# Attention and two mixtures of experts on one core: gate rounds in three shares, and another order of products in the first token pair

**Trace summary.** One profiled execution on the slowest core, in us unless ns is written; L12 is line 12 of the kernel. 1 busy time (PEld: TensorE's weight loads), 2 busy tenths in 40 slices (PEclk: granted clock), 3 DMA queues, 4 the chain that ended last, 5 costly groups with the idle time before them and its releaser, 6 DMA issues.

```text
span 974.4 us, 25643 instructions
## 1 busy us (share of the span) xinstructions
PE 950.7 (98%) x9740; PEld 891.5 (91%) x9740; DVE 727.9 (75%) x2023; ACT 563.2 (58%) x1370; POOL 616.9 (63%) x563
## 2 busy tenths in 40 slices
PE   6999999899999999999999999999999999999998
PEld 4778665599999999999999999999999999999998
DVE  6777756488886787678767876787678767876775
ACT  5777623445576666556655665566556655665542
POOL 5555420245877497749774977497749784978453
PEclk9999999999999999999999999999999999999999
DMA  5788779602002200220022002200220022001111
GB/s 205 249 292 294 265 286 401 248 2 88 1 2 88 87 1 2 88 88 2 1 88 87 2 1 88 88 2 1 87 88 2 1 87 88 1 1 44 44 45 65
DMA packets 36953, 87.70 MB, mean 90 GB/s; under 512 B 3041, under 2 KB 3041, under 8 KB 36833
## 3 DMA queue, kind: packets, MB, share of 16 engines
q1 hardware_dynamic: 36832, 86.07, 24.3%
HBM read 81.35 MB, written 4.72 MB: 88 GB/s over the span
## 4 chain that ended last, share of the span: by engine, by line
PE 85%; DVE 7%; ACT 4%; issue 3%; DMA 1%; SPq 0%; POOL 0%; DVEq 0%; ACTq 0%; POOLq 0%
PE bank L974 22%; PE bank L976 21%; PE bank L978 21%; PE bank L934 7%; PE bank L862 2%; PE bank L652 2%; ACT scores L1039 2%; PE bank L700 1%; PE bank L917 1%; PE bank L641 1%; DMA raw<-big_w_in 1%; DVE acc L1572 1%; PE bank L685 1%; DVE s_sum L1500 1%; DVE s_sum L1488 1%
## 5 line engine op out<-in xcount | busy, mean ns | idle before, releaser
L569 POOL TENSOR_TENSOR s_split<-s_sum,s_split 128x512 fp32r<-128x512 f32 x288 | 367.7, 1296 | 190.2 <-ACT s_split L1123 187.5
L1572 DVE SCALAR_TENSOR_TENSOR acc<-bank,gate_now,acc 128x256 f32<-128x256 f32 x441 | 222.5, 515 | 147.6 <-PE bank L978 146.8
L1123 ACT ACTIVATE s_split<-s_sum 128x512 fp32r<-128x512 f32 x288 | 181.5, 632 | 253.8 <-DVE s_sum L1483 138.3
L974 PE MATMUL bank<-t_split,s_split 128*128 128x256 f32 x1008 | 281.0, 279 | 3.2 <-DVE acc L1572 3.0
L976 PE MATMUL bank<-t_split,s_split 128*128 128x256 f32 x1008 | 279.0, 277 | 0.0
L978 PE MATMUL bank<-t_split,s_split 128*128 128x256 f32 x1008 | 279.0, 277 | 0.0
L974 PEld LDWEIGHTS bank<-t_split,s_split 128*128 128x128 f32 x1008 | 189.3, 188 | 7.9 <-DVE acc L1572 4.2
L978 PEld LDWEIGHTS bank<-t_split,s_split 128*128 128x128 f32 x1008 | 189.7, 188 | 0.0
L976 PEld LDWEIGHTS bank<-t_split,s_split 128*128 128x128 f32 x1008 | 189.3, 188 | 0.0
L974 PE MATMUL bank<-t_split,a 128*128 128x256 f32 x576 | 161.0, 279 | 0.3 <-DVE acc L1566 0.3
L976 PE MATMUL bank<-t_split,a 128*128 128x256 f32 x576 | 159.6, 277 | 0.0
(11 more groups left out here) (224 smaller groups left out, 1972.0 us busy)
## 6 DMA issues: line engine op xcount, KB each, us to landing
raw<-big_w_in SPq DMA_DIRECT2D x14, 2048.0 KB, 8.2
mid_raw<-slot_w_in SPq DMA_DIRECT2D x8, 1024.0 KB, 8.7
early_raw<-slot_w_in SPq DMA_DIRECT2D x8, 1024.0 KB, 9.9
ring_raw<-slot_w_in SPq DMA_DIRECT2D x7, 1024.0 KB, 6.0
late_raw<-slot_w_in SPq DMA_DIRECT2D x6, 1024.0 KB, 9.4
q_ring<-q_tiles SPq DMA_DIRECT2D x18, 256.0 KB, 5.7
k_ring<-k_tiles SPq DMA_DIRECT2D x18, 256.0 KB, 5.3
out_rows<-acc SPq DMA_DIRECT2D x18, 256.0 KB, 2.0
```

The lines of the kernel that those rows point to most:

```text
L569: pool.tensor_tensor(s_split[:, i, 1, :, :], s_sum[:, i, :, :], s_split[:, i, 0, :, :].bitcast(F32), ALU.subtract)\
L974: pe.matmul(to, left[:, 0, f, :], t_place(parity, k, 0)[:, f, :], start=(f == 0 and k in FRESH), stop=False, skip_group_check=k not in FRESH)
L1123: act.activation(s_split[:, i, 0, :, :], s_sum[:, i, :, :], ACT.Copy).then_inc(s_hi_ready, 1)
L1572: done = dve.scalar_tensor_tensor(out=to, in0=got, scalar=gate, in1=to, op0=ALU.mult, op1=ALU.add)
```

**Old kernel.**

| what | value |
|---|---|
| median of 3 runs | 977.72 us (976.59 to 979.8) |
| the profiled execution, its own time | 976.18 us |
| its span | 974.4 us |
| TensorE matmuls busy | 950.7 us, 98% |
| VectorE busy | 727.9 us, 75% |
| ScalarE busy | 563.2 us, 58% |
| GpSimd busy | 616.9 us, 63% |
| granted TensorE clock, 190 to 312 us | 1.00 |

**Task.**

```python
def _moe2_ref(x, w_gate, w1, w2):        # x 2304x512, 8 experts, F 1024
    logits = x @ w_gate
    logits = logits - logits.max()
    P = np.exp(logits)
    for _ in range(8):
        P /= P.sum(1, keepdims=True) + 1e-09
        P /= P.sum(0, keepdims=True) + 1e-09
        P *= N / E
    out = np.zeros((N, D), dtype=np.float32)
    for e in range(E):
        h = np.maximum(x @ w1[e], 0.0)
        out += P[:, e:e + 1] * (h @ w2[e])
    return out
```

**Patch.** In the first pair the products go in the order A11, A12, A22, S1, S2, S4, S3. The third writes bank 7, and the other banks follow from that. The next pair's hidden layer, and VectorE's sums for it, come one product later (`HIDDEN_LATE` is 3 in place of 2). The share of the maximum moves from the fifth product of the first pair to the first of the second, the exponential on ScalarE ahead of the copies of the sums, and the first row sums to the third product of the second pair. The rounds get other places, at least four products apart, and VectorE does each in shares: the reciprocal of the column sums ahead of an add, the scaling by it behind the add and the sums of the next pair, the row sums and their reciprocals behind the next product, the division by them and the new column sums behind the one after. The reciprocals go to SBUF and no longer to PSUM.

```diff
...
     GATE_TILE_PAIR = TP - 2
     DOUBLE = (B11, B21, T1)
     PHASE = 112
-    GATES_AT, MAX_AT, SHARE_AT, EXP_AT = (0, 1), (0, 2), (0, 4), (1, 0)
-    ROUND_AT = [(1, 4), (2, 1), (2, 4), (3, 2), (4, 0), (5, 0), (6, 0), (7, 0)]
-    assert all(k in FRESH for _, k in [GATES_AT, MAX_AT, SHARE_AT, EXP_AT] + ROUND_AT)
+    GATES_AT, MAX_AT, SHARE_AT, ROWS_AT_FIRST = (0, 1), (0, 2), (1, 0), (1, 2)
+    ROUND_AT = [(2, 0), (2, 4), (3, 2), (4, 0), (4, 4), (5, 2), (6, 0), (7, 0)]
+    assert all(k in FRESH for _, k in [GATES_AT, MAX_AT, SHARE_AT] + ROUND_AT)
+    ROWS_SLOTS = [PRODUCTS * p + k for p, k in [ROWS_AT_FIRST]] + [PRODUCTS * p + k + 1 for p, k in ROUND_AT[:-1]]
+    assert all(b - a >= 3 for a, b in zip(ROWS_SLOTS, [PRODUCTS * p + k for p, k in ROUND_AT]))
     assert len(ROUND_AT) == SINKHORN_ROUNDS
     UNSCALED = ROUND_AT[-1][0]
     assert ROUND_AT[-1][1] == 0
...
     SCALED_IN = {(0, 7): (0, 4), (1, 0): (4, 7), (1, 1): (7, 10), (1, 2): (10, 12), (1, 3): (12, 14)}
     assert max(b for _, b in SCALED_IN.values()) == 2 * UNSCALED
-    def bank_of(p, at):
-
-        return (PRODUCTS * p + at) % 3
-
-    def products_of(p):
-
-
-        return (A11, A22, S1, S2, A12, S4, S3) if p == TP - 1 else range(PRODUCTS)
+    def bank_of(p, at, first):
+
+        return (0, 1, 7, 2, 0, 2, 0)[at] if first and p == 0 else (PRODUCTS * p + at) % 3
+
+    def products_of(p, first):
+
+
+        if first and p == 0:
+            return (A11, A12, A22, S1, S2, S4, S3)
+        return (A11, A22, S1, S2, A12, S4, S3) if p == TP - 1 else (A11, A12, S1, S2, A22, S4, S3)
+
+    HIDDEN_LATE = 3
     with ExitStack() as ctx:
         def sem(name):
...
                     pe.matmul(to[:, 2 * P:2 * P + 1], ones[0:1, :], one_stat[0:1, 1:2], start=True, stop=True)
                 if (p, k) in ROUND_AT:
                     pe.wait_ge(gate_vec, 5 + ROUND_AT.index((p, k)))
-                    pe.matmul(to[:, 2 * P:2 * P + GATES], ones[:, :], gate_stat[:, 0:GATES], start=True, stop=True)
+                    pe.matmul(to[:, 2 * P:2 * P + GATES], ones[:, :], gate_stat[:, 0, :], start=True, stop=True)
             def product(e, p, at, k, parity, first):
                 n, slot = TP * e + p, (parity + p) % 2
                 if not first or PRODUCTS * p + at >= 3:
-                    pe.wait_ge(added, PRODUCTS * n + at - 2)
+                    pe.wait_ge(added, PRODUCTS * n + at - (1 if first and p == 0 and at > 4 else 2))
                 if first:
                     gate_step(p, at)
                 if p == 0:
...
                     i = (S1, S2, S4, S3).index(k)
                     pe.wait_ge(s_lo_ready, 4 * n + i + 1)
                     left = s_split[:, i, :, :, :]
-                to = bank[bank_of(p, at)][:, 0:HD2]
+                to = bank[bank_of(p, at, first)][:, 0:HD2]
                 for f in range(HF):
                     pe.matmul(to, left[:, 0, f, :], t_place(parity, k, 0)[:, f, :], start=(f == 0 and k in FRESH), stop=False,
                               skip_group_check=k not in FRESH)
...
                 for p in range(TP):
                     ahead = not (last and p == TP - 1)
                     e1, p1, parity1, n1, before = next_pair(e, p, parity, first)
-                    for at, k in enumerate(products_of(p)):
-                        if ahead and at == (2 if first and p == 0 else 0):
+                    for at, k in enumerate(products_of(p, first)):
+                        if ahead and at == (HIDDEN_LATE if first and p == 0 else 0):
                             for s in range(2):
                                 hidden(e1, p1, parity1, s, n1, before)
                         if not last and (p, at) == (G_TILE_PAIR, 3):
...
                 act.wait_ge(s_sum_ready, 8 * n + 4 + (1, 2, 4, 3)[i])
                 if before:
-                    act.wait_ge(product_ready, PRODUCTS * (n - 1) + (S1, S2, S4, S3)[i] + 1)
+                    act.wait_ge(product_ready, PRODUCTS * (n - 1) + products_of((n - 1) % TP, n == 1).index((S1, S2, S4, S3)[i]) + 1)
                 act.activation(s_split[:, i, 0, :, :], s_sum[:, i, :, :], ACT.Copy).then_inc(s_hi_ready, 1)
...
                     if not last and p == W2_TILE_PAIR + 1:
                         weight_hi(e + 1, 1 - parity, T1, w2_rows)
                     relu_halves(n1, (parity1 + p1) % 2, 1, before)
+                    if first and p == SHARE_AT[0]:
+
+                        act.wait_ge(gate_vec, 4)
+                        act.wait_ge(eps_ready, 2)
+                        act.activation(gates[:, 0:TILES, 0:GATES], gates[:, 0:TILES, 0:GATES], ACT.Exp, bias=one_stat[:, 2:3])\
+                           .then_inc(gate_act, 1)
                     if not first and p == 0:
                         weight_hi(e, parity, T3, w2_rows)
                     if crunch:
...
                     if crunch:
                         weight_hi(e + 1, parity1, T2, w2_rows)
                     sum_hi(n1, 1, before)
-                    if first and p == SHARE_AT[0]:
-
-                        act.wait_ge(gate_vec, 4)
-                        act.wait_ge(eps_ready, 2)
-                        act.activation(gates[:, 0:TILES, 0:GATES], gates[:, 0:TILES, 0:GATES], ACT.Exp, bias=one_stat[:, 2:3])\
-                           .then_inc(gate_act, 1)
                     scale_acc(scaled[1:2])
                     if not last and STACK_TILE_PAIR <= p < STACK_TILE_PAIR + GROUPS:
                         g_hi(e + 1, 1 - parity, p - STACK_TILE_PAIR)
...
             kept = gates[:, 0:TILES, 0:GATES]
-            def rows_then_columns(small):
-
-                link(dve.tensor_reduce(row_stat[:, :], gates[:, 0:TILES, :], AX.X, ALU.add))
-                inv = small[:, 2 * P + 2 * GATES:2 * P + 2 * GATES + TILES]
-                link(dve.reciprocal(inv, row_stat[:, :]))
-                link(dve.tensor_tensor(kept, kept, inv.unsqueeze(2).to_broadcast([P, TILES, GATES]), ALU.mult))
-                dve.tensor_reduce(gate_stat[:, 0:GATES], gates[:, :, 0:GATES].rearrange("p t g -> p g t"), AX.X, ALU.add)\
-                   .then_inc(gate_vec, 1)
-
             def gate_step(p, k):
-                small = bank[bank_of(p, k)]
+                small = bank[bank_of(p, k, True)]
                 if (p, k) == GATES_AT:
                     link(dve.tensor_copy(kept, small[:, 2 * P:2 * P + TILES * GATES].rearrange("p (t g) -> p t g", t=TILES)))
                     dve.tensor_reduce(one_stat[:, 0:1], kept, AX.XY, ALU.max).then_inc(gate_vec, 1)
...
                     dve.tensor_reduce(one_stat[0:1, 1:2], small[0:1, 2 * P:3 * P], AX.X, ALU.max).then_inc(gate_vec, 1)
                 if (p, k) == SHARE_AT:
                     dve.tensor_scalar(one_stat[:, 2:3], small[:, 2 * P:2 * P + 1], -1.0, None, ALU.mult).then_inc(gate_vec, 1)
-                if (p, k) == EXP_AT:
-                    dve.wait_ge(gate_act, 1)
-                    rows_then_columns(small)
                 if (p, k) in ROUND_AT:
-                    inv = small[:, 2 * P + GATES:2 * P + 2 * GATES]
-                    link(dve.reciprocal(inv, small[:, 2 * P:2 * P + GATES]))
-                    scaled = dve.scalar_tensor_tensor(out=kept, in0=kept, scalar=float(N) / EXPERTS,
-                                                      in1=inv.unsqueeze(1).to_broadcast([P, TILES, GATES]), op0=ALU.mult, op1=ALU.mult)
-                    if (p, k) == ROUND_AT[-1]:
-                        scaled.then_inc(gate_vec, 1)
-                        dve.wait_ge(gate_vec, 5 + SINKHORN_ROUNDS)
-                    else:
-                        link(scaled)
-                        rows_then_columns(small)
+                    link(dve.reciprocal(gate_stat[:, 1, :], small[:, 2 * P:2 * P + GATES]))
+                if (p, k) == ROUND_AT[-1]:
+                    scale_columns().then_inc(gate_vec, 1)
+                    dve.wait_ge(gate_vec, 5 + SINKHORN_ROUNDS)
+
+            def scale_columns():
+                return dve.scalar_tensor_tensor(out=kept, in0=kept, scalar=float(N) / EXPERTS,
+                                                in1=gate_stat[:, 1, :].unsqueeze(1).to_broadcast([P, TILES, GATES]), op0=ALU.mult, op1=ALU.mult)
+
+            def gate_share(p, at):
+
+
+                n = PRODUCTS * p + at
+                if (p, at) in ROUND_AT[:-1]:
+                    link(scale_columns())
+                if n in ROWS_SLOTS:
+                    if n == ROWS_SLOTS[0]:
+                        dve.wait_ge(gate_act, 1)
+                    link(dve.tensor_reduce(row_stat[:, 0, :], gates[:, 0:TILES, :], AX.X, ALU.add))
+                    link(dve.reciprocal(row_stat[:, 1, :], row_stat[:, 0, :]))
+                if n - 1 in ROWS_SLOTS:
+                    link(dve.tensor_tensor(kept, kept, row_stat[:, 1, :].unsqueeze(2).to_broadcast([P, TILES, GATES]), ALU.mult))
+                    dve.tensor_reduce(gate_stat[:, 0, :], gates[:, :, 0:GATES].rearrange("p t g -> p g t"), AX.X, ALU.add)\
```

(19 more changed lines are left out.)

**Forecast.** TensorE was taken to bound the kernel where the change acts. 2.3 us lost in the first pair less 1.0 us back gave 1.3 us (0.13%) slower: 979.0 us, between 976.2 and 981.4, with 0.82 for within 0.3%.

**Effect.** Change in run time: +1.9%.

The changed kernel takes 995.54 us (median of 4, 994.3 to 996.37), against 977.15 us before in the same comparison: a ratio of 1.019, with a 95% interval of 1.0168 to 1.0212. That is 18.4 us slower.

The account below looks back on a forecast made before the run.

Parts of the forecast that it names:

- the rounds in shares would keep VectorE ahead and give 1.0 us back: Gate rounds in three shares, and later in the second pair, keep VectorE ahead of TensorE, so two stops go: 1.0 us back.
- The first pair, predicted to lose 2.3 us: Second pair's first product starts at about 203.8 in place of 201.49, with the moved share matmul ahead: 2.3 us lost.
- The wait of TensorE from the second product's end to the maximum: First pair: TensorE idle from 190.4 to 192.65, no longer partly filled by the next pair's first layer; all behind 0.9 us later.
- the wait for the sums of the next pair: VectorE's sums for the second pair move one product back, 1.45 us, their last low part ending at 203.3 instead of 200.98.
- The 1.0 us back: TensorE's stops of about 0.5 us before 212.69 and 0.3 us before 233.25, plus 0.1 us refill each, should go.
- The strongest way to the other side: First pair's sums not late, as VectorE catches up in idle time; all four stops, 2.3 us, go: 975.4 us.
- new stops where two rounds share a pair: Pairs two to four, beside the second expert's weights: needed for more than 0.3% slower; chance of slower 0.13.

**Why the prediction was wrong, and what the cause is.**

The prediction said 979.0 us (976.2 to 981.4), no difference beyond 0.3%. Measured are 995.54 us, a ratio of 1.019.

**The main cause.** The main cause of the 18.4 us is that the change moved the reciprocals of a gate round from PSUM to SBUF and, at the same time, put the operations that read them right behind VectorE's sums, where GpSimd works. That part of the change made token pairs three to eight 14.0 us longer. The rest, 5.6 us in the profiled executions, is the first pair.

**The step that failed: that the rounds in shares would keep VectorE ahead and give 1.0 us back.** It took for granted that the round's operations last as long as before, 0.31 us. But with the reciprocals in SBUF, 16 operations of VectorE read two SBUF operands. They took 1.16 and 1.00 us on average, up to 2.23 us, and 12 of the 16 ended just behind a running operation of GpSimd. VectorE was busy some 12 us longer with them, and TensorE waited 9.0 us for the column sums, 5.65 us of it in one piece in the fifth pair, where it had not waited at all before. The diff had both the new operands and the new place, and the page of before had GpSimd's work on the sums as its costliest group; the prediction gave the move to SBUF no time at all:

```profile
L569 POOL TENSOR_TENSOR s_split<-s_sum,s_split 128x512 fp32r<-128x512 f32 x288 | 367.7, 1296 | 190.2 <-ACT s_split L1123 187.5
```

Runs show how the two parts act together. With the reciprocals in SBUF as the only change to the kernel before, it took 982.7 us, 7 us more. With the whole change, but the shares ahead of the adds, it took 984.2 us with the reciprocals in SBUF and 980.4 us with them in PSUM; pairs three to eight were then 4.2 and 0.3 us longer than before, and not 14.0. So neither the new places of the rounds nor cutting them into shares ahead of the adds costs anything to speak of, two operands in SBUF cost 4 to 7 us, and the full price needs the place behind the sums as well.

That place costs in two ways, which no run parts. The operations wait longer for GpSimd there: 12 of the 16 met it and were 12.5 us longer in all than 0.30 us each, against 10 operations and 6.3 us ahead of the adds. And the column sums are ready later: in the wait of 5.65 us the long operations account for 3.0 us, and an estimate from the same rows leaves 2.7 us for the place itself. The prediction had this second price at nothing too, since it did not count how far ahead of TensorE the last share would be done.

**The first pair, predicted to lose 2.3 us: the mechanism was right, the size was right only at full clock.** The wait of TensorE from the second product's end to the maximum came as predicted, 2.04 us in one piece, and so did the wait for the sums of the next pair, 1.63 us. Where the clock stayed at 1.00 (the run with shares ahead of the adds and SBUF), the second pair's first product started 16.6 us behind the first one of the first pair (187.25 to 203.87), against 14.0 before: 2.6 us lost, and 2.9 us by the end of the second pair. But in the changed kernel two stretches of about 3.3 us at half the clock followed the two waits, and the loss was 5.6 us. Each stretch costs about 1.4 us: the first two pairs take 29.4 us with both and 26.6 us without. A third, of 4 us, came with the wait of 5.65 us. The prediction had no term for the clock. With the new first pair but each round in one go and its reciprocals in PSUM the kernel took 982.4 us, and with eight matmuls filled into the first wait 979.4 us.

**The 1.0 us back**, for two stops of TensorE in pairs three and four, came in part: with the shares ahead of the adds and the reciprocals in PSUM, these pairs took 0.5 and 0.4 us less than before. The 0.5 us came from the new places, since it was there with rounds in one go too. In the kernel before, the starts of the matmuls show only 0.8 us in these two stops (0.49 us and 0.34 us); the prediction added a refill to times that already held it. But the fifth pair took 1.2 us more, since the change puts two rounds into it. The net is nothing.

**The strongest way to the other side**, all stops gone and 975.4 us, did not come near. The prediction looked for slower outcomes only in new stops where two rounds share a pair, and put 0.13 on them; such stops came in pairs three and five, and others in pair seven, which has one round, through operations that had become longer and column sums that came later.

**The sum.** In the profiled executions, TensorE's waits for VectorE in the first expert's products are 14.6 us against 1.2 before, three stretches at half the clock cost about 4.2 us if each costs the 1.4 us of the first two (an estimate), and the start of the products is 0.3 us later. That makes 17.9 of the 19.9 us between the two spans. What the rest is stays open; the third stretch is longer than the others, and behind each wait the pipeline has to fill again.

**Open.** Shares behind the sums with reciprocals in PSUM were not tried: TensorE may write the same bank at that time. By the Trainium skill, page "PSUM — Partial Sum Buffer", section "PSUM bank collisions raise a hardware error", two engines must not access the same bank and quadrant of partitions at the same time; no run here shows it. So what the later place of the shares costs by itself, without the long operations, is not measured; the 2.7 us above are an estimate for one wait.

**What to carry to other kernels.**

Before moving a small operand of VectorE from PSUM to SBUF, ask whether the operation then reads two SBUF operands, and what GpSimd runs at that moment: each such operation can last until GpSimd's is done, here up to 2.23 us in place of 0.30. When a chain of small operations is cut into shares, count how far ahead of its reader the last share will be done. A small operation of 0.3 us in a chain on which TensorE waits matters by where it stands, not by its size. When work that filled a wait is moved away from it, count the whole wait, and allow for a stretch at half the clock behind it: it came in three kernels here and not in a fourth with the same wait.

**What the runs showed of the hardware that was not expected.**

- In the changed kernel VectorE's operations on 128x144 elements with both operands in SBUF took 0.30 us with GpSimd idle and 0.63 to 2.23 us with GpSimd running, ending 0.16 or 0.17 us behind GpSimd's operation. With one operand in PSUM all 16 of the kernel before took 0.31 us, though GpSimd was running in nine of them.
- An idle time of TensorE of 2.04 us, behind a stretch with the granted clock at 1.00, was followed by some 3 us at 0.50 in the changed kernel and in those with rounds in one go and with shares in PSUM. The same wait of 2.05 us in the kernel with shares ahead of the adds and reciprocals in SBUF was followed by 1.00. Of ten executions of the kernel with rounds in one go, the four with a mean clock of 1.000 took 978.3 to 981.0 us, and the six with 0.995 to 0.998 took 982.3 to 984.6 us. What decides it no run shows.
